# Gate logits from x and the gated units instead of from x1, with the routing steps between the out products of batch 1

**Trace summary.** How to read it: one execution, slowest core, us unless ns; L and a number is a source line. 1 busy time by engine, 2 the same in 40 slices (tenths; PEclk the granted TensorE clock), 3 DMA queues, 4 the chain that set the end, 5 groups by cost and what they waited for, 6 DMA issues and landing times.

```text
span 458.4 us, 9531 instructions
## 1 busy us (share of the span) xinstructions
PE 412.0 (90%) x3535; PEld 344.0 (75%) x3536; DVE 238.6 (52%) x405; ACT 196.6 (43%) x302; POOL 61.5 (13%) x75
## 2 busy tenths in 40 slices
PE   6498997999989999999952599999999999999992
PEld 5376897998577799998631488778888888877882
DVE  2655595752256546446748551892116455488210
ACT  2323784111324365114550144883227465687330
POOL 2100120000000012000025201122112211121110
PEclk9989999999959999999975589999999999999998
DMA  8659800014136040007470364696113929283110
GB/s 319 235 182 360 347 1 0 1 41 165 49 117 232 18 171 0 1 0 250 138 300 1 118 227 139 223 359 245 46 46 105 328 59 338 100 302 127 46 36 21
DMA packets 23149, 66.38 MB, mean 145 GB/s; under 512 B 1918, under 2 KB 1934, under 8 KB 23120
## 3 DMA queue, kind: packets, MB, share of 16 engines
q1 hardware_dynamic: 20496, 58.33, 35.7%
q0 software_dynamic: 2624, 7.63, 4.9%
HBM read 59.66 MB, written 7.08 MB: 146 GB/s over the span
## 4 chain that ended last, share of the span: by engine, by line
PE 83%; DVE 5%; issue 5%; POOL 2%; ACT 2%; DMA 2%; ACTq 0%; DVEq 0%; POOLq 0%
PE ps L926 22%; PE ps L929 21%; PE ps L930 21%; PE ps L1138 3%; PE ps L946 3%; PE ps L1079 2%; PE ps L977 2%; POOL experts L375 2%; PE ps L959 2%; PE ps L1131 2%; PE ps L988 2%; PE ps L1087 1%; PE ps L1059 1%; DMA att<-att_in 1%; DVE wsg_lo L608 1%
## 5 line engine op out<-in xcount | busy, mean ns | idle before, releaser
L602 DVE TENSOR_TENSOR experts<-raw,experts 128x1024 f32 (+1 forms) x60 | 71.0, 1221 | 16.0 <-ACT experts L417 15.5
L417 ACT CAST experts<-raw 128x1024 f32 (+1 forms) x64 | 65.3, 1050 | 4.3 <-issue 4.3
L870 DVE TENSOR_TENSOR hT_lo<-ps,hT_hi 128x512 fp32r<-128x512 f32 x30 | 20.8, 692 | 84.4 <-ACT hT_hi L534 84.4
L926 PE MATMUL ps<-experts,xsT_hi 128*128 x120 | 48.4, 403 | 1.9 <-DVE xsT_lo L749 1.9
L929 PE MATMUL ps<-experts,xsT_hi 128*128 x120 | 49.1, 409 | 0.0
L926 PE MATMUL ps<-experts,hT_hi 128*128 x120 | 48.9, 408 | 0.0
L930 PE MATMUL ps<-experts,xsT_lo 128*128 x120 | 47.7, 398 | 0.0
L930 PE MATMUL ps<-experts,hT_lo 128*128 x120 | 46.8, 390 | 0.0
L929 PE MATMUL ps<-experts,hT_hi 128*128 x120 | 46.8, 390 | 0.0
L926 PE MATMUL ps<-wsg_hi,vn_hi 128*128 128x384 f32 x96 | 32.2, 335 | 2.6 <-DVE vn_lo L686 2.6
L398 POOL DMA_INDIRECT out<-y,sidx x15 | 18.9, 1262 | 102.2 <-ACT y L540 98.4
(11 more groups left out here) (186 smaller groups left out, 824.1 us busy)
## 6 DMA issues: line engine op xcount, KB each, us to landing
raw<-w SPq DMA_DIRECT2D x32, 1024.0 KB, 5.8
att<-att_in SPq DMA_DIRECT2D x12, 768.0 KB, 4.5
att<-att_in SPq DMA_DIRECT2D x12, 512.0 KB, 6.6
x<-x_sb SPq DMA_DIRECT2D x12, 256.0 KB, 2.3
wsg_f<-w_sg SPq DMA_DIRECT2D x1, 2304.0 KB, 14.7
win_f<-w_in SPq DMA_DIRECT2D x2, 1024.0 KB, 9.1
wout_f<-w_out SPq DMA_DIRECT2D x1, 1024.0 KB, 16.8
bsg_sb<-b_sg SPq DMA_DIRECT2D x1, 384.0 KB, 16.7
```

The lines of the kernel that those rows point to most:

```text
L417: nc.scalar.copy(experts[:, ds(slot + c * CH, CH)], raw[:, c * CH:(c + 1) * CH]).then_inc(s_hi, 1)
L602: nc.vector.tensor_tensor(experts[:, ds(slot + (MAT + c * CH), CH)], raw[:, c * CH:(c + 1) * CH], experts[:, ds(slot + c * CH, CH)], ALU.s ...
L870: v.tensor_tensor(hT_lo[:, ks, :], ps[:, 3 + n, :].rearrange("p (k t) -> p k t", k=KF // 2), hT_hi[:, ks, :], ALU.subtract).then_inc(s_hT, 1)
L926: mm(bank, a_hi, b_hi, start=first, stop=False)
```

**Old kernel.**

- time, median of 3 runs: 460.65 us (457.36 to 460.85)
- profiled execution, its own time: 460.11 us
- its span in the profile: 458.4 us
- granted clock of TensorE, mean of the span: 0.947
- TensorE busy: 412.0 us, 90%
- VectorE, ScalarE, GpSimd busy: 238.6, 196.6, 61.5 us
- granted clock, 125 to 245 us / 245 to 265 us: 0.92 / 0.50
- TensorE busy, 245 to 265 us: 8.5 of 20 us
- start to start of two passes of 384 columns in the mix: 0.17 us (98.27 and 98.44)
- slot products, start 251.97: 1.49 us
- x1 block to memory, issue to landing: 2.3 us

**Reference program.**

```python
out[:, :, chunk] = softmax(scale * q_c @ k_full.T) @ v_full   # local attention: 32 queries, 64 keys
h = gelu(x @ w_in)                       # 512 -> 1024 features, halves u and v
v_n = (v - mu) / sqrt(var + 1e-6) * g_ln
v_s = einsum('ts,bsd->btd', w_sg, v_n) + b_sg[None, :, None]   # the mix over the sequence
gated = u * v_s
x1 = x + gated @ w_out                   # the out product
logits = x1 @ w_gate                     # 8 experts
local_gate = sigmoid(x1 @ w_local)       # a token under 0.5 takes its argmax, others the expert before it
e = argmax(logits) or the expert of the token before
out[b, s] = softmax(logits)[e] * (relu(x1 @ w1[e]) @ w2[e])
```

**Patch.** The logits are computed as x w_gate + gated (w_out w_gate), where the nine columns of w_out w_gate are made once in batch 0 (a product of w_gate with a transposed copy of w_out from memory, and four small transposing products). The x part is taken from the transposed x that the product with w_in already holds, after its second u unit; the gated part from the transposed gated units, during and after the mix. Both in two passes: high and low gate columns side by side (18 columns) with the high operand, and the high gate columns with the low operand; the matrix `pick` adds the two halves when the token rows are made. The six transposes of x1, their copies and the two logit groups go. In batch 0 the next batch's scores and the first transpose of probabilities stand between the out units; in batch 1 the token rows and the routing steps do, on TensorE as on VectorE. Expert 0's first matrix is split during the mix, its second one on ScalarE after the logits and on VectorE behind the routing; expert 1's first matrix goes to VectorE behind that, and GpSimd splits nothing. A slot in the expert arena now holds high and low of the first matrix and then high and low of the second.

```diff
@@ -236,7 +244,11 @@
 
 
         SCORE, VALUE, PROB_T, X_T, V_OUT = 0, 2, 4, 5, 6
-        TOKENS = VALUE
+        GATES, TOKENS = PROB_T, X_T
+        ROW, CARRY, RANK, SLOTS, CHANCE = 6, 7, 4, 5, 6
+
+        def score_bank(j):
+            return V_OUT if j < 2 else SCORE
 
         def unit_bank(m):
...
@@ -273,7 +285,9 @@
         attention_chunks = [range(K)] + [range(0)] * (J - 2) + [range(K, NWIN)]
         norm_chunks = range(NWIN, NWIN + NWSG)
 
-        early_chunks = [range(j * NSPLIT // J, (j + 1) * NSPLIT // J) for j in range(J)]
+        def place(c):
...
@@ -316,16 +330,21 @@
                         load_win(slice(FU, 2 * FU), s_winv)
                     if b == 0 and g == J - 1:
                         load_weights()
+                if b == 0:
+                    sp.wait_ge(s_x, J)
+                    sp.dma_start(woutT[:, :, :], w_out_t.rearrange("(k p) n -> p k n", p=P)).then_inc(s_woutT, 16)
                 if b + 1 < B:
                     sp.wait_ge(s_gated, (b + 1) * NX)
                     load_att((b + 1) * J + NATT - 1)
                 else:
-                    load_raw(0)
+                    load_raw(0, range(NRAW))
+                    load_raw(1, range(NRAW // 2))
                 for j in range(J):
                     sp.wait_ge(s_x1, b * J + j + 1)
-                    sp.dma_start(x1_dram[b * S + j * P:b * S + (j + 1) * P, :], x_sb[:, j, :]).then_inc(s_x1_out, 16)
-            for e in range(1, E):
...
                                             ).then_inc(s_rstd, 1)
 
 
-            pool.wait_ge(s_x1_out, 16 * B * J)
-
-            for c in range(NSPLIT // 2):
-                pool.wait_ge(s_hi, NSPLIT + c + 1)
-                nc.gpsimd.tensor_tensor(experts[:, SLOT + MAT + c * CH:SLOT + MAT + (c + 1) * CH], raw[:, c * CH:(c + 1) * CH],
-                                        experts[:, SLOT + c * CH:SLOT + (c + 1) * CH], ALU.subtract).then_inc(s_lo_w1, 1)
+            for j in range(J):
+                pool.wait_ge(s_x1_out[j], 16 * B)
             pool.wait_ge(s_index, 1)
 
...
@@ -490,35 +507,42 @@
                 if b == 0:
                     for n in range(NWIN + NWSG, NWEIGHT):
                         high_weight(n)
+                def copy_gates(f):
+                    act.wait_ge(s_lgT_ps, 2 * b + f + 1)
+                    nc.scalar.copy(lgT[0:2 * NG, f * HALF:(f + 1) * HALF], ps[0:2 * NG, GATES + f, 0:HALF]).then_inc(s_lgT, 1)
+
                 for n in range(NX):
                     f, c = divmod(n, FU // P)
                     act.wait_ge(s_gated, b * NX + n + 1)
                     nc.scalar.copy(gT_hi[:, c, f * HALF:(f + 1) * HALF], gated[:, n % 2]).then_inc(s_gT_hi, 1)
-                for j in range(J):
-                    if b == B - 1:
-                        if j == 0:
-                            act.wait_ge(s_unit, B * NUNIT - J)
-                        for c in early_chunks[j]:
-                            high(c, 0, 16)
-                    act.wait_ge(s_x1T_ps, b * J + j + 1)
-                    nc.scalar.copy(x1T[:, :, j * P:(j + 1) * P],
-                                   ps[:, 6 + j % 2, :].rearrange("p (k t) -> p k t", k=K)).then_inc(s_x1T, 1)
-
-                for f in range(2):
-                    act.wait_ge(s_lgT_ps, 2 * b + f + 1)
-                    nc.scalar.copy(lgT[0:NG, f * HALF:(f + 1) * HALF], ps[0:NG, 4 + f, 0:HALF]).then_inc(s_lgT, 1)
+                    if b == 0 and n == 1:
+                        act.wait_ge(s_wowT_ps, 1)
+                        nc.scalar.copy(wowT[0:NG, :], ps[0:NG, V_OUT, :]).then_inc(s_wowT, 1)
+                    if b == 0 and n == 2:
+                        act.wait_ge(s_wow_ps, 1)
+                        nc.scalar.copy(wow2[:, :, 0:NG], ps[:, V_OUT + 1, 0:FU // P * NG].rearrange("p (k e) -> p k e", e=NG)
+                                       ).then_inc(s_wow_hi, 1)
+                    if b == B - 1 and 1 <= n <= NSPLIT // 2:
+                        high(n - 1, 0, 16)
+                    if n == NX - 2:
+                        copy_gates(0)
+                copy_gates(1)
 
             act.wait_ge(s_logit_sb, B)
             nc.scalar.activation(gate_e, logit[:, :, E], ACT.Exp, scale=-1.0).then_inc(s_expl, 1)
             act.wait_ge(s_shift, 1)
             nc.scalar.activation(expl, expl, ACT.Exp).then_inc(s_expl, 1)
 
+            act.wait_ge(s_unit, (B - 1) * NUNIT + NGELU + NX)
+            for c in range(NSPLIT // 2, NSPLIT):
+                high(c, 0, 16)
+
+            act.wait_ge(s_tile, 3)
+            nc.scalar.activation(onehot_t[:, :, 1, :], onehot_t[:, :, 0, :], ACT.Copy, scale=p_no[:, 0:1]).then_inc(s_places, 1)
+
+            act.wait_ge(s_unit, B * NUNIT)
             for c in range(NSPLIT // 2):
                 high(c, SLOT, 32)
-
-
-            act.wait_ge(s_tile, 3)
-            nc.scalar.activation(onehot_t[:, :, 1, :], onehot_t[:, :, 0, :], ACT.Copy, scale=p_no[:, 0:1]).then_inc(s_places, 1)
 
...
+                                        experts[:, ds(slot + place(c), CH)], ALU.subtract).then_inc(s_lo, 1)
 
             def low_weight(n):
                 hi, whole, lo, _ = weight_chunks[n]
                 dve.wait_ge(s_whi, n + 1)
                 nc.vector.tensor_tensor(lo, whole, hi, ALU.subtract).then_inc(s_wlo, 1)
+
+            dve.wait_ge(s_const, NCONST)
+            nc.vector.tensor_tensor(pick[:, :], ident[0:2 * NG, 0:NG], ident[0:2 * NG, NG:2 * NG], ALU.add).then_inc(s_pick, 1)
 
             for b in range(B):
                 def scores_to_shifted(b, j):
                     g = b * J + j
                     dve.wait_ge(s_scores, g + 1)
...
                 low_gT(NX - 1)
 
-                for j in range(J):
+                def add_x(j):
                     dve.wait_ge(s_unit, b * NUNIT + NGELU + NX + j + 1)
                     nc.vector.tensor_tensor(x_sb[:, j, :], unit_bank(NGELU + NX + j), x_sb[:, j, :], ALU.add
                                             ).then_inc(s_x1, 1)
-                    if b == B - 1:
-                        for c in early_chunks[j]:
-                            low(c, 0, c + 1)
-                if b + 1 < B:
-                    scores_to_shifted(b + 1, 0)
-
-                dve.wait_ge(s_x1_out, b * (16 * J) + 16 * J)
-
+
+                add_x(0)
                 dve.wait_ge(s_logit, b + 1)
                 q = slice(b * (P // B), (b + 1) * (P // B))
                 nc.vector.tensor_copy(logit[q, :, :], ps[q, TOKENS, 0:R * NG].rearrange("p (r e) -> p r e", r=R)
                                       ).then_inc(s_logit_sb, 1)
+                if b + 1 < B:
+                    add_x(1)
+                    scores_to_shifted(b + 1, 0)
+                    for j in range(2, J):
+                        add_x(j)
 
 
...
+            add_x(1)
 
             dve.wait_ge(s_expl, 2)
             step(v.tensor_reduce(lsum, expl, axis=AX, op=ALU.add))
...
             dve.wait_ge(s_local, 2)
             dve.wait_ge(s_carry, 1)
-            step(v.tensor_copy(carry_in, ps[:, 2, 0:1]))
+            step(v.tensor_copy(carry_in, ps[:, CARRY, 0:1]))
             step(v.scalar_tensor_tensor(code, carry_on, carry_in, local, ALU.mult, ALU.add))
             step(v.tensor_tensor(onehot_e[:, :, :], code_of[:, :, :], bc(code, E), ALU.is_equal))
...
                 slots(r)
+            add_x(4)
+            add_x(5)
 
             dve.wait_ge(s_bank5, 1)
-            taken, its_p, its_r = (ps[:, 5, n * NCOL:(n + 1) * NCOL] for n in range(3))
+            taken, its_p, its_r = (ps[:, SLOTS, n * NCOL:(n + 1) * NCOL] for n in range(3))
             step(v.tensor_copy(gidx_f, its_r))
             v.scalar_tensor_tensor(gidx[:, :], its_p, float(R), gidx_f, ALU.mult, ALU.add).then_inc(s_index, 1)
...
@@ -859,9 +903,15 @@
             step(v.scalar_tensor_tensor(gidx_f, its_p, float(R), gidx_f, ALU.mult, ALU.add))
             step(v.tensor_scalar(sidx_f, taken, -2.0 * T, 2.0 * T, ALU.mult, ALU.add))
             v.tensor_tensor(sidx[:, :], sidx_f, gidx_f, ALU.add).then_inc(s_bank5_out, 1)
+            for c in range(NSPLIT // 2, NSPLIT - 2):
+                low(c, 0, c + 1)
             low_xsT(0)
             dve.wait_ge(s_chance_ps, 1)
-            v.tensor_copy(pslot[:, :], ps[:, 6, 0:NCOL]).then_inc(s_pslot, 1)
+            v.tensor_copy(pslot[:, :], ps[:, CHANCE, 0:NCOL]).then_inc(s_pslot, 1)
+            for c in range(NSPLIT - 2, NSPLIT):
+                low(c, 0, c + 1)
+            for c in range(NSPLIT // 2):
+                low(c, SLOT, NSPLIT + c + 1)
 
 
...
@@ -937,18 +985,20 @@
                     pe.wait_ge(s_qk[g % NATT], 16 * (g // NATT + 1))
                     if j:
                         pe.wait_ge(s_sub, g)
+                    if b and j == 2:
+                        pe.wait_ge(s_x1, b * J)
                     for h in range(HP):
...
-                        transpose_prob(j + 1)
+                        transpose_prob(b, j + 1)
                 v_product(J - 2, second)
 
```

(175 more changed lines are left out.)

58 lines of the change are left out of this document (38 added, 20 removed).

**Forecast.** TensorE was taken to bound the kernel up to the routing, then wait on a chain of small steps. Batch 1 gains 17.9 us, batch 0 gains 1, late splits lose 2: 17 us, 460.65 to about 444, between 438 and 451.

**Effect.** Faster: a run takes 3.1% less time than it did.

The changed kernel takes 447.73 us (median of 4 runs, 446.33 to 449.23), the kernel before 460.75 us beside it. The medians are 13.0 us apart; the ratio of the two is 0.9691 with a 95% interval of 0.9648 to 0.9734, so 3.1% faster. The forecast was 444 us, 438 to 451.

What follows compares the result with a forecast made beforehand.

Steps and rivals of the forecast that it cites:

- The GpSimd term: Batch 1 routing: with GpSimd's subtraction moved to VectorE, a 2.36 us scan and two like steps fall to about 0.2, 6 us less.
- The end of the stretch: After batch 1's last out unit: slot products 1.4, x1 store about 2.5, gather 3.6, transposes and split 3.0, 10.5 us remaining.
- The late splits: Eight chunks split behind the routing on VectorE may hold up the first expert tile: 2 us lost.
- The overlap term: Batch 1, routing moved between out units: 36.6 us less 10.5, 3.4, 3 and 4.8, plus 3.0 of transposes, 17.9 us gained.
- The batch 0 term: Batch 0: rearrangement frees about 7 us, w_gate times w_out^T costs about 4.6, x gates up to 2.7; 1 us gained.
- The gate passes ahead of batch 1's out product: Batch 1: of 5.4 us of new gate passes, 4.8 us now stand before the out product.

**Why the prediction was right, and where its terms were off.**

The forecast was 444 us, 438 to 451, 17 us faster; the kernel takes 447.7 us, 13 us faster. The direction and the main mechanism were right and the time is inside the range; two terms were mis-sized, and two smaller ones came out better than forecast, which hid part of that.

**The main cause of the gain** is that the stretch from batch 1's first out pass to the first expert product became shorter, from 54.9 to 35.6 us (19.3 us), while the work put ahead of it costs 7.2 us. Two more kernels stand between the two and tell three steps apart. With only GpSimd's subtraction moved to VectorE, in the kernel before, the stretch was 49.6 us: 5.3 us less, and the time fell from 460.5 to 454.9 us. With all of the change except the overlap of routing and out units it was 40.7 us: 8.9 us less again. These 8.9 us all lie ahead of the token rows, from the first out pass to the first token row (26.1 us against 17.2), where the x1 transposes, the two logit groups and the copies had stood; behind it the two kernels take 23.5 and 23.6 us. With the overlap it was 35.6 us: 5.1 us less, and the time went from 453.2 to 447.7. The three steps add up to 19.3 because each starts where the one before it ends; what a part is worth in another order, the subtraction on GpSimd in the changed kernel above all, where most of the routing is hidden, was not run.

**The GpSimd term was right.** The forecast read the 2.36 us of a 12-element scan as a wait for GpSimd's subtraction and expected 6 us. With that subtraction taken away alone the scan took 0.18 us, three steps lost 6.2 us, and the stretch 5.3. In the kernel before, each long step is about one GpSimd subtraction long (9.26 us for four, 2.3 each) and ends as one of them ends, and the reduction between them keeps its 0.23 us. The Trainium skill, "SBUF — State Buffer", section "Who interferes with whom", says that a VectorE instruction with two SBUF inputs and a GpSimd instruction that reads SBUF contend, that one in a mode that uses both of its ports contends with GpSimd as well, that the one that comes second is then blocked for the whole of the other, and that a reduction never contends on trn2. The traces agree as far as they show it: 2.36 us for the scan with two inputs and 0.23 for the reduction. The one-input tensor_scalar took 2.04 us; that it ran in the mode with both ports is not shown.

**The end of the stretch was right.** The forecast left 10.5 us behind the last out unit (slot products, store of x1, gather, transposes, split); 10.2 us were measured, and the store was what held the gather, as forecast. The late splits were to cost the first tile 2 us; from the first expert product to the end it was 0.7 us longer, and in a kernel with the same splits not longer at all, so no cost is shown.

**The overlap term was too high.** The forecast had 17.9 us gained net of 4.8 us of gate passes ahead, so 22.7 us in the stretch itself, where 19.3 were measured. Two errors make up these 3.4 us.

The first is the clock: the forecast counted the out passes of batch 1 as if they kept their 0.23 us. TensorE's granted clock fell from 1.0 to 0.50 (1.2 GHz) at about 220.8, in the token rows, and stayed there until 227.6, and the twelve out passes in it took 0.43 us each, 5.4 us in place of 2.7. The comparison with the kernel that does the routing behind the out product gives the same: the out units took 8.2 us longer with the routing between them, 3.4 for the token rows, about 2 for the small products and 2.7 for the clock. And where the fall was only 3.4 us long, in two later kernels with an extra block in the mix, the stretch was 33.8 and 34.5 us. The kernel before has the fall at its token rows too, but not among dense passes. In batch 1 it came at 235.7, where TensorE mostly waited for VectorE. In batch 0 it came among the small products of attention, and there it cost nothing that can be seen: in two kernels with the same batch 0 the stretch from the first out pass to batch 1's first x transpose took 33.9 us both times, once with 6.2 us of it at the low clock (from 126.5 on) and once with 3.4 (130.3 to 133.7).

The second is a reading. The forecast took back 3.0 us for x1 transposes ahead of its starting point, as for five at their length of 0.60 us. But it counts from the start of the fifth of six, so only four stand ahead, and each costs 0.45 us from start to start (211.41 to 211.77, and 0.32 in place of 0.23 for the pass behind it): 1.8 us, 1.2 less. Here the starts decide and not the lengths.

**The batch 0 term had the wrong sign.** The forecast was 1 us gained; the profiled runs show 3.65 us lost up to batch 1's first x transpose. The product of w_gate and w_out^T cost what was forecast (3.6 + 1.05 us), and the first mix pass came 1.9 us later with the x gates ahead of it, inside the 0 to 2.7 allowed. But 2.1 us of gate passes over the gated units now stand in the mix as well, for which the forecast has no term. And the return was smaller: the stretch from the first out pass to that transpose went from 33.9 to 28.6 us, 5.3 in place of 7. The token rows stand in the out product there too, with the clock at 0.50 from 115 to 121.8. In a run in which the clock did not fall there the stretch took 26.2 us, 7.7 less than before; so the freed time itself was forecast well, and the fall took 2.4 us of it. Other runs put this milestone at 135.1 (a kernel with the old batch 0) and at 133.3 to 137.8 (four with the new one), so the 3.65 is uncertain by about 2 us.

**The sum.** Measured against the forecast of 17 us, the stretch gave 3.4 less and batch 0 4.6 less. The gate passes ahead of batch 1's out product cost 3.6 in place of 4.8, and the end 0.7 in place of 2: 1.2 and 1.3 better. That leaves 11.3 us, the difference of the two profiled executions; the medians are 13.0 apart. So the time lies nearer to the forecast than its terms do, partly by luck: misses of 8 us stand against 2.5 the other way and a spread of the runs of 3 to 6 us.

Whether the clock falls at a block of token rows, and for how long, differs from run to run. In batch 0, with the same code, it fell for 6.8 us in the changed kernel, for 3.4 us in another and not at all in a third (the clock at 1.00 from 112 to 134), and the stretch took 28.6, 27.6 and 26.2 us. Of the twelve real blocks in the profiled runs that keep them whole, two in each of six kernels, the clock fell at eleven, 1.5 to 4.9 us after the first row, and nine times before the block ended. A block of the same products put in the middle of the mix left the clock at 1.0. Spreading the rows one by one between out passes left it at 0.50 for 13.6 and 10.2 us, and the time was 456.9 us. The Trainium skill, "TensorE: Matmul & The Clock Gate", section "What's actually happening", says that the gate's watch runs freely and does not start with the kernel, so that the moment of a change moves from run to run. That moment does move here, and the lengths of 6.8, 3.4 and 0 us at one and the same block do not speak against it; which of the products in and around the block make a fall likelier was not separated and stays open.

**What to carry to other kernels.**

When a serial chain of small steps stands between two dense stages, it pays to place its steps between independent units of the stage before: here that hid 8.4 us of waits and brought 5 us. Count the dense passes around small matmuls at the low clock as well as the high one: a fall of the clock that cost nothing visible among waits and small products doubled the time of the dense passes in it, 2.7 us more for twelve. Take what a matmul costs from the distance of two starts and not from its length. And look first for steps on one engine that last as long as an instruction of another: four subtractions moved from GpSimd to VectorE, to a place where nothing waited for them, were alone worth 5.5 us in the kernel before, the cheapest part of the change.

**What the runs showed of the hardware that was not expected.**

A 128-row pass of 512 columns and a 9-column product in fp32, in turn, took 0.80 us for the pair at the full clock, where the two among their own kind take 0.23 and 0.28. That is 0.29 us more for each pair, so twelve rows in a block were much cheaper than twelve rows between passes.

The granted clock fell, without any idle time of TensorE, in a block of 3.39 us of 9-column products, and not in each run: at the same block of the same code it was at 0.50 for 6.8 us in one run, for 3.4 us in another and at 1.00 throughout in a third.
